# TensorE's order of a step in the attention and routing stage: 128x128-tile work first, then 128x64, then 128x32

## The diff under test

Within a step `scores` moves from behind `turn_probs` to behind `turn_x`. Nothing is added or removed; the orders of the other engines stay.

```diff
                         turn_probs(i - 2, k - 2)
-                    if exists(i):
-                        scores(i, k, g)
                     if exists(i - 4):
                         sum_logits(i - 4, k)
                     if exists(i - 3):
                         turn_x(i - 3, (GT * par + k - 3) % 8)
+                    if exists(i):
+                        scores(i, k, g)
                     if exists(i - 2):
                         values(i - 2, (k - 2) % 4, g - (k < 2))
```

## The computation

```python
# block-diagonal attention, 8 batches x 8 heads x 576 tokens x 64, chunks of 64 tokens
scores = scale * np.matmul(q_c, k_c.transpose(0, 1, 2, 4, 3))
attn   = softmax(scores, over keys of the chunk)
x      = np.matmul(attn, v_c)            # -> 4608 tokens x 512
# soft mixture of experts, 32 slots
logits = x @ phi                         # 4608 x 32
d      = softmax(logits, over tokens)    # dispatch weights
slot_input = d.T @ x
slot_out   = relu(slot_input @ w1[e]) @ w2[e]      # 8 experts, 4 slots each
x      = softmax(logits, over slots) @ slot_out
# second stage
h      = np.maximum(np.maximum(x @ w1, x @ w2), x @ w3)
out    = h @ w_out
```

## The kernel as it stood

| what | value |
|---|---|
| time, median of 3 (range) | 400.82 us (399.92 to 401.32) |
| the profiled execution's own time | 398.76 us |
| its span | 397.0 us |
| busy over the span: PE, PEld, DVE, ACT, POOL | 96%, 53%, 61%, 46%, 18% |
| in the stretch 90 to 120 us, of 30 us: PE, PEld, DVE, ACT | 30.00, 22.07, 26.35, 15.83 us |
| in the same stretch: granted TensorE clock, DMA share, GB/s | 1.00, 0.92, 327 |

### Its profile

How to read it: one execution, slowest core, us unless ns; L and a number is a source line. 1 busy time by engine, 2 the same in 40 slices (tenths; PEclk the granted TensorE clock), 3 DMA queues, 4 the chain that set the end, 5 groups by cost and what they waited for, 6 DMA issues and landing times.

```text
span 397.0 us, 9197 instructions
## 1 busy us (share of the span) xinstructions
PE 381.6 (96%) x3310; PEld 211.9 (53%) x3310; DVE 241.9 (61%) x535; ACT 183.4 (46%) x338; POOL 73.0 (18%) x82
## 2 busy tenths in 40 slices
PE   7799999999999999999997899999999999999997
PEld 3676767777777774444332344444444444444444
DVE  7878888878897895375687635544444444444410
ACT  1454555545454553022646444544555445555521
POOL 4000000000000000000001434433333333333310
PEclk9999999999999999999999999999999999999999
DMA  7889899999899989799970010111111111111122
GB/s 253 290 321 338 293 362 315 308 335 334 317 334 309 335 314 367 290 390 412 408 277 0 0 54 37 71 53 54 54 53 53 53 53 53 53 53 53 53 81 79
DMA packets 21369, 78.02 MB, mean 197 GB/s; under 512 B 3296, under 2 KB 3552, under 8 KB 17248
## 3 DMA queue, kind: packets, MB, share of 16 engines
q1 hardware_dynamic: 21344, 77.67, 53.2%
HBM read 68.22 MB, written 9.44 MB: 196 GB/s over the span
## 4 chain that ended last, share of the span: by engine, by line
PE 83%; DVE 5%; DMA 4%; ACT 2%; issue 2%; POOL 1%; SPq 1%; DVEq 0%; ACTq 0%; POOLq 0%
PE bank L644 32%; PE bank L424 8%; PE bank L401 8%; PE bank L627 8%; PE bank L411 4%; DMA arena<-kT 4%; PE bank L433 4%; PE bank L550 4%; PE bank L578 4%; PE bank L441 3%; PE bank L449 3%; DVE w_max L916 2%; PE bank L456 2%; PE bank L686 1%; PE bank L463 1%
## 5 line engine op out<-in xcount | busy, mean ns | idle before, releaser
L644 PE MATMUL bank<-ring 128*128 128x512 f16 x630 | 144.6, 379 | 3.5 <-POOL ring L1177 3.3
L644 PEld LDWEIGHTS bank<-ring 128*128 128x128 f16 x630 | 61.1, 98 | 79.1 <-issue 5.4
L944 DVE SCALAR_TENSOR_TENSOR ring<-bank,ring 128x512 f32<-128x512 f32 x54 | 37.4, 692 | 81.5 <-ACT ring L1080 81.4
L1177 POOL TENSOR_TENSOR ring<-ring 128x512 f16<-128x512 f32 x54 | 62.6, 1161 | 107.3 <-ACT ring L1086 107.3
L1086 ACT CAST ring<-ring 128x512 f16<-128x512 f32 x54 | 33.2, 616 | 55.3 <-DVE ring L952 55.3
L627 PE MATMUL bank<-work,logits 128*128 (+1 forms) x162 | 43.8, 379 | 1.4 <-DVE ring L952 0.9
L1080 ACT ACTIVATE ring<-bank 128x512 f32<-128x512 f32 x54 | 32.2, 596 | 26.6 <-PE bank L627 26.6
L952 DVE SCALAR_TENSOR_TENSOR ring<-bank,ring 128x512 f32<-128x512 f32 x54 | 37.4, 692 | 5.7 <-POOL ring L1177 0.3
L424 PE MATMUL bank<-arena,work 128*64 128x128 f32 x576 | 39.4, 279 | 1.5 <-ACT work L984 1.5
L993 ACT COPY work<-bank 128x512 f32<-128x512 f32 x36 | 21.1, 586 | 42.3 <-PE bank L433 42.2
L401 PE MATMUL bank<-arena 128*64 128x128 f32 x576 | 39.2, 279 | 1.4 <-DMA arena<-kT 1.4
(11 more groups left out here) (124 smaller groups left out, 367.3 us busy)
## 6 DMA issues: line engine op xcount, KB each, us to landing
ring<-experts SPq DMA_DIRECT2D x27, 1024.0 KB, 7.8
arena<-qT SPq DMA_DIRECT2D x18, 512.0 KB, 4.6
arena<-kT SPq DMA_DIRECT2D x36, 256.0 KB, 5.3
arena<-v SPq DMA_DIRECT2D x36, 256.0 KB, 3.6
out<-ring SPq DMA_DIRECT2D x35, 256.0 KB, 2.0
arena<-experts SPq DMA_DIRECT2D x5, 1024.0 KB, 8.3
arena<-w SPq DMA_DIRECT2D x12, 384.0 KB, 14.2
work<-wout SPq DMA_DIRECT2D x1, 1024.0 KB, 7.8
```

What stands on the lines that cost most here:

```text
L644: mm = pe.matmul(bank[6 + m % 2][:, :], left, right, start=(r == 0), stop=(r == 3 * FB - 1))
L944: dve.scalar_tensor_tensor(m2[f % 2], bank[3 - 3 * (f % 2) + 1][:, :], H_DOWN, m1[f % 2], ALU.mult, ALU.max).then_inc(m2_done, 1)
L1177: pool.tensor_tensor(h_lo[par][:, f, :], h32[f % 2], h_hi[par][:, f, :], ALU.subtract)\
```

## Timing with the edit

Slower: a run takes 4.9% more time than it did.

| kernel | median, us (range) | ratio to before, 95% interval |
|---|---|---|
| before | 401.07 (399.92 to 401.73) | |
| after | 419.75 (418.87 to 423.05) | 1.0494 [1.0453, 1.0535] |

What follows compares the result with a forecast made beforehand. The prediction took a loop through three engines as the first stage's bound: 3.62 + 0.81 = 4.43 us a step against 3.80, so 32 x 0.6 = 19 us on 400.8, 420; it predicted 419.5 us, range 410 to 427.

Steps and rivals of the forecast that it cites:

- a loop over several engines: First stage: a loop through three engines replaces TensorE as the bound, 4.43 us a step against 3.80; slower had chance 0.93.
- The loop that was named: Scores to end of the partial logits' copy, 3.62 us, then summed logits and transpose of x, 0.81: 4.43 us a step.
- the swallowed dispatch: Every fourth step: TensorE's idle time swallows most of the dispatch, cancelled by VectorE's group work delaying some maxima; no size given.
- The sum: Steps i = 4 to 35 of the first stage: 32 x 0.6 = 19 us more, all on the path.
- two changes of tile size: TensorE in the first stage: five changes a step become three, 0.17 us each, bringing 3.80 us to about 3.46.
- Late loads: Experiments' rival: later loads of q, k, v cost the time; new order with shorter maximum stays at 418 to 421 us.
- Costs on TensorE itself: Experiments' rival: slower matmuls or the granted clock; new order with shorter maximum stays at 418 to 421 us.

## Afterwards

### Why the prediction was right, and what it left out

The forecast was 419.5 us (410 to 427), slower by 19; measured were 419.75 us, 18.7 more than before. The direction and the kind of cause were right; that the number fits so closely is in part luck, since one of the two loops that cost the time was not in it. The main cause: the reorder put the transpose of x and the summed logits ahead of the scores of the same step, though they hang, through VectorE and ScalarE, on the scores of the step before. What had two steps of time now had one. Two such loops close: a plain step takes 4.31 us where TensorE's work had taken 3.80, and the two steps of every four in which VectorE also works for the group take 4.72 and 4.88. With the step that has the dispatch, 4.31 us now and 4.66 before, four steps take 18.2 us against 16.1. Shortening VectorE's maximum, which lies in both loops, by half a microsecond gave the new order 13.6 us and the old one nothing.

- That a loop over several engines takes the place of TensorE as the bound: right. The shorter maximum shows it, and so does the cure: with the consumers one step later and the logits kept earlier, the new order took 391.2 us.
- The loop that was named, over the exponentials and the copy of the partial logits: a true one, but by itself not what has to go. It was put at 4.43 us and measures 4.31. The prediction read 3.62 us from the scores to the end of the copy, in a step of the kernel before in which the copy also had to wait for the partial logits themselves. These matmuls (L441) end at 106.82 + 0.43 = 107.25 us, and the copy starts at 107.31, 0.69 us behind the start of the exponentials. In the kernel after it starts 0.53 us behind it (105.35 to 105.88), and the way is 3.45 us. The loop ends last in one step of four only, the plain one. With the summed logits alone moved, the kernel took 402.8 us; with that copy moved ahead of the exponentials in the new order, 418.6. Taking this loop away is not enough to gain anything clear, since the second loop stays.
- What the prediction left out: a second loop of nearly the same length, over VectorE's normalisation and the transpose of x. With the transpose alone moved ahead of the scores the kernel took 417.9 us, so this loop alone is enough for nearly the whole loss. With the normalisation moved right behind the shift instead, in the new order, the kernel took 412.95 us, still 12.8 us more than the kernel before beside it: the first loop then costs its share. The second measures 4.04 us in a plain step, just under the first, and 4.72 and 4.94 where VectorE also sums or takes the maximum of a group. A third loop, through the memory bank of the summed logits, came to 4.32 us once the normalisation stood ahead of the copy that frees that bank; with this copy moved ahead again, at one step more of depth, the time went from 410.5 to 391.2 us.
- That the swallowed dispatch and VectorE's work of a group cancel: about right in sum. The time in the step with the dispatch is 0.35 us less than before (4.31 against 4.66), where a plain step is 0.51 more, so 0.86 swallowed; against it 0.41 and 0.57 us more than 4.31 in the two steps with group work. The group's work acts through the normalisation, though, and not, as the prediction said, by delaying maxima.
- The sum: 32 steps at 0.6 us, 19 us. By the undisturbed groups it is 0.54 a step, 17.3 us (18.22 against 16.06 us, eight times). The profiled executions differ by 19.0 us over these steps, with 1.6 from a dip of the clock that had not been foreseen, and by 1.0 us ahead of them. Other executions of the kernel before show a lower clock too: its times go from 398.2 us at a mean granted clock of 1.00 to 403.2 at 0.987, so the medians' difference cannot be put down to the dip. Without the dip the profiled first stages differ by 18.4 us, near the 18.7 of the medians. So a loop put 0.12 us too long, a second one left out, two turns of the program's loop at some 0.4 us each and a start 1.0 us later happen to add up to the forecast.
- That two changes of tile size are worth 0.34 us a step: about right, and hidden in the measured time. With the same pipeline one step deeper, where nothing closes within a step, the new order took 391.2 us and the old order 401.4: 10.2 us, 0.32 a step; by their traces it is 0.28 (14.9 against 16.06 us for four steps). No run varied the tile sizes alone: that the gaps come from them is read from where they stand.

  The Trainium skill, "TensorEngine Tiling (Array Packing)", section Key Properties, says that changing the tiling mode drains TensorE; the trace agrees, with 0.17 to 0.20 us before the first weight load behind each such change and none between scores and values once they are neighbours.
- Late loads as the cause: no. The DMA share fell from 0.91 to 0.82 in 30 to 150 us, as the same bytes are spread over a longer stage, and loads have gone from the chain that ended last, where they had 4% before. Costs on TensorE itself: no, apart from the dip of the clock; its busy time moved from 381.6 to 382.8 us.

With all three loops cut or shortened but the old depth kept, the new order took 401.3 us, level with before: the loop over the normalisation, 3.87 us then in a plain step, still eats what the fewer changes of tile size bring.

### What to carry to other kernels

In a software pipeline over several engines, an order within a step fixes over how many steps each dependence runs. Before an operation is moved ahead of another, follow every input of it back, through the in-order lists of the other engines and the buffers that it overwrites too, to the moved-over one of the step before; if the way takes longer than a step, the move needs one more stage of depth. And a loop that was found is not the only one: work out them all, in the steps with extra work as well, since cutting the longest leaves the next, here 4.31, then 4.04 us.

### What the runs showed of the hardware

The granted clock fell in the kernel after, though in that stretch TensorE never stood for longer than 0.70 us at a time. The windows of its profile (us, busy time of the engines, granted clock, DMA share, GB/s):

```profile
104.00:108.00 4.00, 3.41 (x48) 2.63 (x46) 2.67 (x7) 1.86 (x4) 0.00 (x0) 1.00 0.99 367
108.00:112.00 4.00, 2.64 (x35) 1.93 (x32) 3.28 (x9) 1.27 (x3) 0.43 (x1) 1.00 0.74 264
...
112.00:115.00 3.00, 3.00 (x27) 2.67 (x27) 1.20 (x5) 0.82 (x2) 0.00 (x0) 0.50 0.90 274
```

From 112 to 115 us it was 0.50, the level of 1.2 GHz, behind four microseconds in which PE was busy for 2.64 in pieces, its two waits 0.67 and 0.70 us long. The step that began at 112.46 took 5.72 us and the one before 5.47, where their like take 4.31 and 5.31 (the other step at a turn of the program's loop, 70.13 to 75.44 us): 1.6 us together. In the kernel before the clock stood at 1.00 from 30 to 150 us. That other step had PE busy for 3.90 of its 5.31 us, with two waits of the same kind, and the clock stayed at 1.00. In the kernel with the copy of the partial logits moved ahead, the clock fell right behind both of the same steps (at 76 and 113 us, each time 1.6 us lost); in the one with the transpose alone moved, behind neither. No other profile here has a dip between 20 and 150 us. So the dips in the middle of the first stage came behind the longest steps, but not behind all of them. What decides it stays open; no experiment was made on it. The profile of the kernel after has a second dip at 238 to 242 us, behind the first stage; nine of the eleven experiments' profiles have one between 211 and 244 us, and that of the kernel before has none. So the two profiled spans differ by 21.4 us, more than the medians do.

That an order of TensorE with three changes of tile size in a step, in place of five, takes 10 us off 401 was measured here with everything else alike (391.2 against 401.4 us).
